# A third form of a layer-1 visit, with 416 columns, for experts with 385 to 416 tokens

## The chip, the cores and the metric

The kernel runs on one NeuronCore of a Trainium2 chip. The metric is the device time of one execution in microseconds (us). Three runs of the kernel before took 746.73, 748.33 and 749.57 us: the median is 748.33 us.

## What is computed

Attention with input and forget gates (16 heads of 768 positions, 40 wide) gives 1536 rows of 320 numbers. Then come two layers of experts. In the first, a router sends each row to its two best of 8 experts; in the second each row goes through all 4. The core of the reference is:

```python
x = attention(q, k, v, i_gate, f_gate, o_gate)             # 1536 x 320
top2 = two best of (x @ w_gate + log1p(exp(x @ w_noise)) * noise)
for e in range(8):                                         # layer 1
    for k in range(2):
        mask = top2[:, k] == e
        h = np.maximum(x[mask] @ w1[e], 0.0)               # 320 -> 1024
        out[mask] += top2_w[mask, k, None] * (h @ w2[e])   # 1024 -> 320
for e in range(4):                                         # layer 2
    h = np.maximum(x @ w1[e], 0.0)
    out += p[:, e:e + 1] * (h @ w2[e])
```

The rows of an expert in layer 1 are called its tokens here. 3072 tokens go to 8 experts, 384 each on average. The attention and the router of the reference, worked out on its inputs (seed 0), give experts 0 to 7 these numbers of tokens: 376, 381, 395, 394, 356, 387, 373, 410.

## The kernel before

**Stages.** Attention comes first, then the router, then layer 1, then layer 2. There is no scheduler: each engine has its own program, written out by hand, and the engines meet at semaphores. Nothing but the order of the lines decides what stands where.

**A visit.** In layer 1 an expert is a "visit": its tokens, at most 512 (four tiles of 128), lie as columns in `x_hi`, `x_lo` and `x_end`. All big products are made of float32r pieces, a high and a low part for each operand. A visit has 8 steps, one for each 128 of the 1024 hidden values. In step s TensorE makes

- `mm1(s)`, the function `up`: 8 products with the first matrix into `pH`, whose moving operand has as many columns as the visit has tokens in its tiles (512 or 384 before);
- `mm2(s)`, the function `down`: three products for each tile with 128 hidden columns as the stationary operand and 320 moving columns, into `pY`, one accumulator for each tile.

Between them ScalarE makes `h_hi` (relu, L574), and VectorE makes `h_lo` (L846), both over all 512 columns whatever the visit. `mm1(s + 1)` stands ahead of `mm2(s)` in TensorE's program, so that the two engines have its time for `h_hi` and `h_lo`. The engines also split the next expert's weights into high and low parts (`w_hi` L520, `w_lo` L682), and TensorE transposes the next expert's rows (`prep`).

**Two forms.** VectorE counts once per execution which experts have more than 384 tokens (`tiles`, L801). TensorE's program has a loop of 4 rounds, each with 2 visits (q = 0 and q = 1, since the buffers alternate). At a round's start it loads the two counts (L1192). For each visit it branches (L1170) to one of two bodies, which are both written out in the program: a form with four tiles (512 columns) and one with three (384 columns). The other engines run the same code in any visit. A visit beyond the eighth, for an expert with more than 512 tokens, stands in a second loop that this input doesn't enter.

**Size of the code.** In TensorE's program every product is two instructions, one that loads the stationary operand and one that multiplies. By the order of the built program a body with four tiles is 176 products (96 in `down`, 64 in `up`, 16 transposes) and 21 other instructions, 373 in all; one with three tiles is 152 products and 21 others, 325 in all. The loop of layer 1 has two of each and some 15 instructions of its own: about 1,411. The whole of TensorE's program is about 6,400 instructions, with attention's float32 products counted twice as they stand in the trace.

Of the kernel before, what the change touches and what calls it, by code (L numbers as in the profile page):

```python
# [12 lines left out]
ALU = mybir.AluOpType  # L13
# [5 lines left out]
P = 128  # L19
# [7 lines left out]
NT = N // P  # L27
E1, E2, FF = 8, 4, 1024
SLOT = 512
# [9 lines left out]
MUST = E1  # L39
ST = SLOT // P  # L40
HALF = BLOCK // 2
V2 = BLOCKS * E2
STEPS = NF
ROUNDS1 = {4: (0,), 5: (1,), 6: (2,)}
# [8 lines left out]
SPAN = 2048  # L53
# [4 lines left out]
def build(nc, qk_t, kv_n, o_n, i_g, f_g, wg, wn, noise, w1, w2, probs, out):  # L58
# [8 lines left out]
    with ExitStack() as ctx:  # L67
        def sem(name):
            return ctx.enter_context(nc.semaphore(name))

        def sb(name, shape, dt=F32, scope=ctx):
            return scope.enter_context(nc.sbuf_tensor(name, shape, dt))
# [7 lines left out]
        def weight_tiles(n, scope):  # L80
# [11 lines left out]
        iota8 = sb("iota8", [P, E1])  # L92
        bases = sb("bases", [P, E1 * NT])
        thr_slot = sb("thr_slot", [P, E1, N // SLOT - 1])
        thr_tile = sb("thr_tile", [1, E1])
        over_base = sb("over_base", [P, E1])
        over_even = sb("over_even", [1, OVER // 2, 2])
        over_no = sb("over_no", [P, OVER + 1])
# [11 lines left out]
        dest = sb("dest", [P, 2, NT], U32)  # L110
        eid = sb("eid", [1, OVER + 1], I32)
        tiles = sb("tiles", [1, E1], I32)
        in_use = sb("in_use", [1, OVER])
        counts = sb("counts", [1, 1], I32)
        rowid = sb("rowid", [P, RT], U32)
# [5 lines left out]
        consts = sem("consts")  # L121
# [17 lines left out]
        wh_done, wl_done, h_mm, y_mm, hh_done, hl_done, tr_mm, xh_done, xl_done = (  # L139
            [sem(f"{n}{layer}") for layer in (1, 2)]  # L140
            for n in ("wh_done", "wl_done", "h_mm", "y_mm", "hh_done", "hl_done", "tr_mm", "xh_done", "xl_done"))
        layer1_mm, layer1_out, rt_tiles = (sem(n) for n in ("layer1_mm", "layer1_out", "rt_tiles"))
# [72 lines left out]
        A, incl, pos = (sb(n, [P, E1, NT], F32, rt) for n in ("A", "incl", "pos"))  # L215
# [45 lines left out]
        def step(v, s):  # L261

            return v * STEPS + s

        def out_tile(t):

            row = (t % B) * S + (t // B) * P
            return out[row:row + P, :]
# [7 lines left out]
        def _(sp):  # L276
# [101 lines left out]
            for tt in range(BT):  # L378
                sp.wait_ge(y_added, BT * (V2 - 1) + tt + 1 + ADD_CREDIT)
                sp.dma_start(out_tile(BT * (BLOCKS - 1) + tt), acc[(BLOCKS - 1) % 2][:, tt, :]).then_inc(stored_last, 16)  # L380
# [5 lines left out]
        def _(pool):  # L386
# [26 lines left out]
            def count_up(tile, pattern, base=0, lanes=0):  # L413
                pool.iota(tile, pattern=pattern, base=base, channel_multiplier=lanes, allow_small_or_imprecise_dtypes=True).then_inc(consts, 1)
# [7 lines left out]
            count_up(row_of[:, :, :], [[SPAN, E1], [P, ST]])  # L422
            count_up(tile_of[:, :, :], [[0, 2], [1, NT]])
            count_up(thr_slot[:, :, :], [[SPAN, E1], [SLOT, N // SLOT - 1]], base=SLOT)
            count_up(thr_tile[:, :], [[SPAN, E1]], base=SLOT - P)
            count_up(over_base[:, :], [[SPAN, E1]], base=SLOT)
            count_up(over_no[:, :], [[1, OVER + 1]])
            count_up(over_even[:, :, :], [[2, OVER // 2], [0, 2]])
# [68 lines left out]
        def _(act):  # L497
# [62 lines left out]
            def prep(layer, n, par, col, rounds=(0, 1, 2)):  # L560

                for k in rounds:
                    act.wait_ge(tr_mm[layer], 3 * n + k + 1 + (3 if layer == 0 else 0))
                    src = pT[k % 2]
                    cols = (SLOT, HALF)[layer]
                    r = slice(0, P) if k < 2 else slice(0, HB)
                    act.activation(XH[par][r, k, bass.ds(col, cols)], src[r, 0:cols], ACT.Copy).then_inc(xh_done[layer], 1)  # L567
                    if k == 2:
                        act.activation(XC[par][HB:P, bass.ds(col, cols)], src[HB:P, 0:cols], ACT.Copy).then_inc(xh_done[layer], 1)
# [23 lines left out]
            for half in range(2):  # L593
                c = slice(half * HALF, (half + 1) * HALF)
                for k in range(3):
                    act.wait_ge(tr_mm[0], 3 * half + k + 1)
                    src = pF[half][k]
                    r = slice(0, P) if k < 2 else slice(0, HB)
                    act.activation(XH[0][r, k, c], src[r, 0:HALF], ACT.Copy).then_inc(xh_done[0], 1)
                    if k == 2:  # L600
                        act.activation(XC[0][HB:P, c], src[HB:P, 0:HALF], ACT.Copy).then_inc(xh_done[0], 1)
            act.wait_ge(ys_clear, 16 * (V1 - MUST))
# [15 lines left out]
            for hb in range(2):  # L618
                prep(1, hb, 0, hb * HALF)
            for b in range(BLOCKS):  # L620
                def pair2(j, final):
                    for q in range(2):
                        w = b * E2 + 2 * j + q
                        for s in range(STEPS):
# [3 lines left out]
                            if s in ROUNDS2 and q == 0 and b + 1 < BLOCKS:  # L628
                                prep(1, 2 * (b + 1) + j, (b + 1) % 2, j * HALF, ROUNDS2[s])

# [9 lines left out]
        def _(dve):  # L640
            count = [0]
# [147 lines left out]
            for n in range(2 * NT):  # L789
                k, t = n // NT, n % NT  # L790
# [7 lines left out]
            dve.sem_inc(wl_done[0], 1)  # L798
            dve.memset(f32(XH[0][HB:P, 2, :]), 0.0)
            last = incl[:, :, NT - 1]  # L800
            dve.tensor_tensor(tiles[:, :], incl[0:1, :, NT - 1], thr_tile[:, :], ALU.is_gt).then_inc(rt_tiles, 1)  # L801
            some = [P, E1, N // SLOT - 1]
            rlink(dve.tensor_tensor(over[:, :, :], last.unsqueeze(2).to_broadcast(some), thr_slot[:, :, :], ALU.is_gt))
            rlink(dve.tensor_reduce(more[:, :], over[:, :, :], AX.X, ALU.add))
# [154 lines left out]
        def _(pe):  # L959
# [88 lines left out]

            pe.wait_ge(y_chain, 4 * PAIRS // B)
            pe.wait_ge(in_router, 8 * 16)  # L1050
            pe.wait_ge(consts, 23)

            def logits(b):

# [60 lines left out]
            def up(layer, s, par, xpar, cols, at=0, inc=True, ready=None):  # L1115

                r = slice(at, at + cols)
                o = pH[s % 2][:, r]
                fs = slice(s * P, (s + 1) * P)
                for k in range(2):  # L1120
                    if ready:
                        ready(k)
                    pe.matmul(o, W1H[par][:, k, fs], XH[xpar][:, k, r], start=(k == 0), stop=False)  # L1123
                    pe.matmul(o, W1H[par][:, k, fs], XL[xpar][:, k, r], start=False, stop=False)  # L1124
                    pe.matmul(o, W1L[par][:, k, fs], XH[xpar][:, k, r], start=False, stop=False)  # L1125
                if ready:
                    ready(2)
                pe.matmul(o, W3[par][:, fs], XH[xpar][:, 2, r], start=False, stop=False)  # L1128

                ins = pe.matmul(o, W3[par][:, fs], XC[xpar][:, r], start=False, stop=True)  # L1130
                if inc:
                    ins.then_inc(h_mm[layer], 1)

            def down(s, at, f, par, y):

                hh, hl = HH[s % 2][:, at:at + P], HL[s % 2][:, at:at + P]
                wh, wl = W2H[par][:, f * XD:(f + 1) * XD], W2L[par][:, f * XD:(f + 1) * XD]
                pe.matmul(y[:, 0:XD], hh, wh, start=(f == 0), stop=False)  # L1138
                pe.matmul(y[:, 0:XD], hh, wl, start=False, stop=False)  # L1139
                return pe.matmul(y[:, 0:XD], hl, wh, start=False, stop=(f == NF - 1))  # L1140

            def visit1(v, j, q, count):

                def mm1(s):
                    pe.wait_ge(hl_done[0], step(v, s) - 2 + 1 + H_CREDIT)
                    up(0, s, q, q, count * P, ready=s == 0 and (lambda k: pe.wait_ge(xl_done[0], 3 * v + 4 + k)))

                def mm2(s):
                    pe.wait_ge(hl_done[0], step(v, s) + 1 + H_CREDIT)
                    if s == 0:  # L1150
                        pe.wait_ge(wl_done[0], PIECES * (v + 1))
                    for tt in range(count):
                        if s == 0:
                            pe.wait_ge(y_copied[tt // 2], 2 * v + tt % 2 - 2 + 1 + COPY_CREDIT)
                        ins = down(s, tt * P, s, q, pY[tt])
                    ins.then_inc(y_mm[0], 1)

                pe.wait_ge(wl_done[0], PIECES * v + 3)
                mm1(0)
                for s in range(STEPS):  # L1160
                    if s + 1 < STEPS:
                        mm1(s + 1)
                    mm2(s)
                    if s + 1 in ROUNDS1:
                        if s + 1 == min(ROUNDS1):
                            pe.wait_ge(xin[1 - q], 16 * ST * (j + 1))
                        prep(0, v + 1, xrows[1 - q], ROUNDS1[s + 1])

            def visit_by_count(v, j, q, have):
                with pe.If(have > 0):  # L1170
                    visit1(v, j, q, 4)
                with pe.Else():
                    visit1(v, j, q, 3)

            for n in range(2):
                pe.sem_inc(y_copied[n], COPY_CREDIT)
# [12 lines left out]
            ins.then_inc(over_inv, 1)  # L1189
            pe.wait_ge(rt_tiles, 1)  # L1190
            with pe.Fori(0, MUST // 2) as j:
                have = [pe.value_load(tiles[0:1, bass.ds(2 * j + q, 1)], min_val=0, max_val=1) for q in range(2)]  # L1192
                for q in range(2):
                    visit_by_count(2 * j + q, j, q, have[q])
            pe.wait_ge(over_rows, 1)
# [2 lines left out]
            with pe.If(used > MUST):  # L1198
                with pe.Fori(MUST // 2, V1 // 2) as j:
                    with pe.If(used > 2 * j):  # L1200
                        for q in range(2):
                            visit1(2 * j + q, j, q, 4)
            pe.wait_ge(y_mm[0], STEPS * used + YMM_CREDIT)
            pe.sem_inc(layer1_mm, 1)
            pe.sem_inc(y_mm[1], YMM_CREDIT)
# [93 lines left out]
```

## Time and profile before

| | |
|---|---|
| median of 3 runs | 748.33 us |
| the profiled execution | 751.69 us |
| its span (first to last instruction) | 749.6 us |
| TensorE (PE) busy | 677.4 us, 90% |
| VectorE (DVE) busy | 399.5 us, 53% |
| ScalarE (ACT) busy | 287.1 us, 38% |
| GpSimd (POOL) busy | 100.6 us, 13% |
| mean granted TensorE clock | 0.960 |

The profiled execution is one run with its own time: 2.1 us of it lie outside the span. A busy share is an average over all stages. Idle time of an engine costs only where another engine, or the end of the kernel, waits for it.

### The profile page before, as it was taken

The numbers are of one execution on the slowest core, as the hardware profiler recorded it, in microseconds if no ns is written. First come the engines' busy times: TensorE is split into PE (matmuls) and PEld (weight loads), VectorE is DVE, ScalarE is ACT, GpSimd is POOL, SyncE is SP. The second block draws the span as 40 slices with busy tenths as digits, with TensorE's granted clock in tenths as the row PEclk, the third lists the DMA queues.
The fourth block names the chain that finished last, engine by engine and source line by source line (L and its number), as shares of the span: only waits on it lengthen the run. The fifth ranks groups of instructions, "written<-read, shape, count | busy, mean of one in ns | idle before, by whom it ended". The sixth has DMA issues, their size and how long they took to land.

```text
span 749.6 us, 11050 instructions
## 1 busy us (share of the span) xinstructions
PE 677.4 (90%) x4028; PEld 606.8 (81%) x4030; DVE 399.5 (53%) x667; ACT 287.1 (38%) x470; POOL 100.6 (13%) x137
## 2 busy tenths in 40 slices
PE   2999944689999999999639999999999999999997
PEld 2889612689898898898638898898888988998887
DVE  7677578456445365365235545545554554454522
ACT  6644520345435345345214333333342332432311
POOL 5433303220210210200060200201200001000000
PEclk9999975699999999999969999999999999999999
DMA  7667793446445355350156342352442423423000
GB/s 209 153 146 179 217 332 87 110 133 193 127 121 166 105 166 177 105 154 35 38 175 188 114 129 85 106 154 92 134 120 63 126 84 114 146 67 88 0 0 35
DMA packets 32566, 93.12 MB, mean 124 GB/s; under 512 B 4848, under 2 KB 14832, under 8 KB 32528
## 3 DMA queue, kind: packets, MB, share of 16 engines
q1 hardware_dynamic: 25040, 76.23, 34.8%
q0 software_dynamic: 3264, 11.15, 5.3%
q10 hardware_dynamic: 4224, 5.24, 1.9%
q8 instruction: 24, 0.39, 0.2%
q14 instruction: 14, 0.11, 0.0%
HBM read 79.49 MB, written 13.11 MB: 124 GB/s over the span
## 4 chain that ended last, share of the span: by engine, by line
PE 85%; DVE 6%; issue 3%; POOL 2%; DMA 1%; ACT 1%; another core or an unknown queue 1%; DVEq 0%; ACTq 0%; POOLq 0%
PE pY L1138 12%; PE pY L1140 12%; PE pY L1139 12%; PE pH L1123 9%; PE pH L1124 9%; PE pH L1125 9%; PE pH L1130 4%; PE pH L1128 4%; PE psS L974 3%; PE psYa L1027 3%; PE pT L1100 1%; PE psYa L1040 1%; PE psF L1061 1%; DVE h_lo L846 1%; PE psD L984 1%
## 5 line engine op out<-in xcount | busy, mean ns | idle before, releaser
L574 ACT ACTIVATE h_hi<-pH 128x512 fp32r<-128x512 f32 x160 | 95.7, 598 | 297.9 <-PE pH L1130 286.9
L846 DVE SCALAR_TENSOR_TENSOR h_lo<-pH,h_hi 128x512 fp32r<-128x512 f32 x160 | 110.5, 691 | 177.1 <-ACT h_hi L574 171.1
L1138 PE MATMUL pY<-w_hi,h_hi 128*128 128x320 f32 x608 | 189.8, 312 | 8.4 <-DVE h_lo L846 8.0
L1140 PE MATMUL pY<-w_hi,h_lo 128*128 128x320 f32 x608 | 188.3, 310 | 0.0
L1139 PE MATMUL pY<-w_lo,h_hi 128*128 128x320 f32 x608 | 188.2, 309 | 0.0
L1123 PE MATMUL pH<-x_hi,w_hi 128*128 128x512 f32 (+2 forms) x324 | 127.7, 394 | 9.6 <-issue 9.6
L1138 PEld LDWEIGHTS pY<-w_hi,h_hi 128*128 128x128 f32 x608 | 114.6, 188 | 18.2 <-issue 11.4
L1124 PE MATMUL pH<-x_lo,w_hi 128*128 128x512 f32 (+2 forms) x324 | 124.4, 384 | 0.0
L1125 PE MATMUL pH<-x_hi,w_lo 128*128 128x512 f32 (+2 forms) x324 | 123.9, 382 | 0.0
L682 DVE TENSOR_TENSOR w_lo<-stage,w_hi 128x1024 fp32r<-128x1024 f32 (+1 forms) x79 | 107.1, 1357 | 25.3 <-ACT w_hi L520 25.2
L1139 PEld LDWEIGHTS pY<-w_lo,h_hi 128*128 128x128 f32 x608 | 114.6, 189 | 4.1
L1140 PEld LDWEIGHTS pY<-w_hi,h_lo 128*128 128x128 f32 x608 | 114.6, 188 | 0.0
L520 ACT ACTIVATE w_hi<-stage 128x1024 fp32r<-128x1024 f32 (+1 forms) x80 | 92.7, 1161 | 0.6 <-DMA stage<-in_w 0.6
L1123 PEld LDWEIGHTS pH<-x_hi,w_hi 128*128 128x128 f32 x324 | 62.1, 192 | 17.7 <-issue 11.4
L1125 PEld LDWEIGHTS pH<-x_hi,w_lo 128*128 128x128 f32 x324 | 61.9, 191 | 11.0
L1124 PEld LDWEIGHTS pH<-x_lo,w_hi 128*128 128x128 f32 x324 | 62.2, 192 | 6.0
L1128 PE MATMUL pH<-x_hi,w_end 128*128 128x512 f32 (+2 forms) x162 | 61.8, 381 | 0.0
L1130 PE MATMUL pH<-x_end,w_end 128*128 128x512 f32 (+2 forms) x162 | 61.7, 381 | 0.0
L460 POOL DMA_INDIRECT xrows<-rows_by_token,rowid x36 | 34.8, 968 | 186.4 <-PE pT L1102 147.2
L567 ACT ACTIVATE x_hi<-pT 128x512 fp32r<-128x512 f32 (+5 forms) x42 | 20.8, 504 | 60.7 <-PE pT L1100 36.3
L486 POOL DMA_INDIRECT G<-results_by_slot,dest x20 | 19.1, 957 | 165.3 <-DVE xrows L874 98.8
L1128 PEld LDWEIGHTS pH<-x_hi,w_end 128*128 128x128 f32 x162 | 30.9, 190 | 5.6
(222 smaller groups left out, 609.0 us busy)
## 6 DMA issues: line engine op xcount, KB each, us to landing
stage<-in_w SPq DMA_DIRECT2D x40, 640.0 KB, 3.9
stage<-in_w SPq DMA_DIRECT2D x40, 512.0 KB, 3.6
stage<-in_w SPq DMA_DIRECT2D x40, 256.0 KB, 3.9
results_by_slot<-acc ACTq DMA_DIRECT2D x8, 640.0 KB, 3.4
qk<-in_qk_t SPq DMA_DIRECT2D x16, 240.0 KB
kv<-in_kv_n SPq DMA_DIRECT2D x8, 480.0 KB
results_by_slot<-acc SPq DMA_DIRECT2D x6, 640.0 KB, 9.4
og<-in_o_n SPq DMA_DIRECT2D x2, 960.0 KB, 9.4
```

Source lines behind the costliest of these rows:

```text
L520: act.activation(hi, src, ACT.Copy).then_inc(wh_done[layer], 1)
L574: act.activation(HH[s % 2][:, :], pH[s % 2][:, :], ACT.Relu).then_inc(hh_done[layer], 1)
L682: dve.tensor_tensor(lo, src, f32(hi), ALU.subtract).then_inc(wl_done[layer], 1)
L846: dve.scalar_tensor_tensor(out=HL[s % 2][:, :], in0=pH[s % 2][:, :], scalar=0.0, in1=f32(HH[s % 2][:, :]), op0=ALU.max, op1=ALU.subtract). ...
L1123: pe.matmul(o, W1H[par][:, k, fs], XH[xpar][:, k, r], start=(k == 0), stop=False)
L1124: pe.matmul(o, W1H[par][:, k, fs], XL[xpar][:, k, r], start=False, stop=False)
L1125: pe.matmul(o, W1L[par][:, k, fs], XH[xpar][:, k, r], start=False, stop=False)
L1128: pe.matmul(o, W3[par][:, fs], XH[xpar][:, 2, r], start=False, stop=False)
L1130: ins = pe.matmul(o, W3[par][:, fs], XC[xpar][:, r], start=False, stop=True)
L1138: pe.matmul(y[:, 0:XD], hh, wh, start=(f == 0), stop=False)
L1139: pe.matmul(y[:, 0:XD], hh, wl, start=False, stop=False)
L1140: return pe.matmul(y[:, 0:XD], hl, wh, start=False, stop=(f == NF - 1))
```

## The change

The count per expert becomes 0, 1 or 2: one for more than 384 tokens and one more for over 416. TensorE's program gets a third body per visit, with four tiles in `down` as before and 416 columns in `up`; it is taken when the count is 1. ScalarE's and VectorE's work of a visit stays as it is, over 512 columns, and so do the loads. VectorE makes one small instruction more, once, and GpSimd one more table of thresholds, at the start.

```diff
+FEW = 32
...
-        thr_tile = sb("thr_tile", [1, E1])
+        thr_tile = sb("thr_tile", [1, 2, E1])
...
-            count_up(thr_tile[:, :], [[SPAN, E1]], base=SLOT - P)
+            count_up(thr_tile[:, 0, :], [[SPAN, E1]], base=SLOT - P)
+            count_up(thr_tile[:, 1, :], [[SPAN, E1]], base=SLOT - P + FEW)
...
-            dve.tensor_tensor(tiles[:, :], incl[0:1, :, NT - 1], thr_tile[:, :], ALU.is_gt).then_inc(rt_tiles, 1)
+            rlink(dve.tensor_tensor(fuller[:, :, :], incl[0:1, :, NT - 1].unsqueeze(1).to_broadcast([1, 2, E1]), thr_tile[:, :, :], ALU.is_gt))
+            dve.tensor_tensor(tiles[:, :], fuller[:, 0, :], fuller[:, 1, :], ALU.add).then_inc(rt_tiles, 1)
...
-            def visit1(v, j, q, count):
+            def visit1(v, j, q, count, cols):
...
-                    up(0, s, q, q, count * P, ready=s == 0 and (lambda k: pe.wait_ge(xl_done[0], 3 * v + 4 + k)))
+                    up(0, s, q, q, cols, ready=s == 0 and (lambda k: pe.wait_ge(xl_done[0], 3 * v + 4 + k)))
...
             def visit_by_count(v, j, q, have):
                 with pe.If(have > 0):
-                    visit1(v, j, q, 4)
+                    with pe.If(have > 1):
+                        visit1(v, j, q, ST, SLOT)
+                    with pe.Else():
+                        visit1(v, j, q, ST, SLOT - P + FEW)
                 with pe.Else():
-                    visit1(v, j, q, 3)
+                    visit1(v, j, q, ST - 1, SLOT - P)
...
-                have = [pe.value_load(tiles[0:1, bass.ds(2 * j + q, 1)], min_val=0, max_val=1) for q in range(2)]
+                have = [pe.value_load(tiles[0:1, bass.ds(2 * j + q, 1)], min_val=0, max_val=2) for q in range(2)]
```

How it moves TensorE's instructions is seen at two places. The first is the head of layer 1's loop, up to the first body, in the kernel before:

```order
L1191 UNCONDITIONAL_BRANCH
L1191 ISA
L1192 TENSOR_LOAD tiles
L1192 ISA x3
L1192 TENSOR_LOAD tiles
L1192 ISA x2
L1170 COMPARE_AND_BRANCH
L1158 ISA
L1145 ISA
L1146 ISA
L1123 MATMUL pH0<-x_hi0,w1_hi0 128x512
```

and now:

```order
L1199 TENSOR_LOAD tiles
L1199 ISA x3
L1199 TENSOR_LOAD tiles
L1199 ISA x2
L1174 COMPARE_AND_BRANCH
L1175 COMPARE_AND_BRANCH
L1162 ISA
L1149 ISA
L1150 ISA
L1127 MATMUL pH0<-x_hi0,w1_hi0 128x512
```

There is a second comparison, and the body with 512 columns still comes first. The second place is where the bodies of the first visit of a round (q = 0) end. Before, the last products of the three-tile body are followed by the branch of the second visit:

```order
L1138 MATMUL pY2<-w2_hi0,h_hi1 128x320
L1139 MATMUL pY2<-w2_lo0,h_hi1 128x320
L1140 MATMUL pY2<-w2_hi0,h_lo1 128x320
L1172 UNCONDITIONAL_BRANCH
L1170 COMPARE_AND_BRANCH
L1158 ISA
```

Now the body with 416 columns stands between the other two, and ends ahead of the three-tile body:

```order
L1142 MATMUL pY3<-w2_hi0,h_hi1 128x320
L1143 MATMUL pY3<-w2_lo0,h_hi1 128x320
L1144 MATMUL pY3<-w2_hi0,h_lo1 128x320
L1177 UNCONDITIONAL_BRANCH
L1162 ISA
L1149 ISA
L1150 ISA
L1127 MATMUL pH0<-x_hi0,w1_hi0 128x384
```

So each visit has 373 more instructions in the program, and the loop has about 2,157 in place of 1,411. The order of what is executed in a visit is the same as before.

## Rows read from the trace of the kernel before

**Rows 1.** The page: busy time by engine, and one DMA queue (packets, MB, share)

```profile
PE 677.4 (90%) x4028; PEld 606.8 (81%) x4030; DVE 399.5 (53%) x667; ACT 287.1 (38%) x470; POOL 100.6 (13%) x137
...
q8 instruction: 24, 0.39, 0.2%
```

**Rows 2.** Windows, visits 2 and 4: us, PE busy (count), clock, DMA share, GB/s

```profile
194.30:225.20 30.90, 30.80 (x176) 1.00 0.45 136
...
257.10:281.80 24.70, 24.02 (x152) 1.00 0.55 162
```

**Rows 3.** Timeline of TensorE: start, duration; steps with 512 and 384 columns

```profile
199.99 0.40 PE L1123 MATMUL pH<-x_hi,w_hi 128*128 128x512 f32 x1
...
201.86 0.30 PE L1138 MATMUL pY<-w_hi,h_hi 128*128 128x320 f32 x1
...
281.90 0.39 PE L1123 MATMUL pH<-x_hi,w_hi 128*128 128x512 f32 x1
...
283.71 0.39 PE L1123 MATMUL pH<-x_hi,w_hi 128*128 128x512 f32 x1
...
149.35 0.34 PE L1123 MATMUL pH<-x_hi,w_hi 128*128 128x384 f32 x1
...
150.74 0.31 PE L1138 MATMUL pY<-w_hi,h_hi 128*128 128x320 f32 x1
```

**Rows 4.** Timeline: first `mm2` of visits 4 and 6; ScalarE and VectorE in visit 5

```profile
260.73 0.41 PE L1138 MATMUL pY<-w_hi,h_hi 128*128 128x320 f32 x1 [0.50 <-DVE h_lo L846]
...
317.26 0.41 PE L1138 MATMUL pY<-w_hi,h_hi 128*128 128x320 f32 x1 [0.97 <-DVE h_lo L846]
...
283.91 0.60 ACT L574 ACTIVATE h_hi<-pH 128x512 fp32r<-128x512 f32 x1 [0.97 <-PE pH L1130]
...
284.54 0.69 DVE L846 SCALAR_TENSOR_TENSOR h_lo<-pH,h_hi 128x512 fp32r<-128x512 f32 x1 [1.46 <-ACT h_hi L574]
```

**Rows 5.** Timeline of TensorE: the first product of visits 1, 2 and 4

```profile
168.97 0.43 PE L1123 MATMUL pH<-x_hi,w_hi 128*128 128x384 f32 x1 [2.43 <-issue]
...
194.40 0.49 PE L1123 MATMUL pH<-x_hi,w_hi 128*128 128x512 f32 x1 [0.83 <-issue]
...
257.19 0.44 PE L1123 MATMUL pH<-x_hi,w_hi 128*128 128x384 f32 x1 [0.67 <-issue]
```

**Rows 6.** Visits' branches: count, ns min/median/max; in 131:140, 140:200, 200:369

```profile
L1170 PEldq COMPARE_BRANCH  x1: 462/462/462, 133.5 to 133.5; - x1
...
L1170 PEldq COMPARE_BRANCH  x2: 80/1816/3551, 165.0 to 194.0; - x2
...
L1170 PEldq COMPARE_BRANCH  x9: 77/173/208, 223.4 to 367.1; - x9
```

**Rows 7.** DMA queues: instruction packets in 131:181, all queues in 181:368, instruction in 368:749.6

```profile
q8 instruction: 6, 0.10, 0.7%
...
q1 hardware_dynamic: 4014, 15.85, 28.8%
q0 software_dynamic: 960, 3.28, 6.6%
q10 hardware_dynamic: 3168, 3.93, 5.7%
q14 instruction: 1, 0.01, 0.0%
...
q8 instruction: 13, 0.21, 0.2%
```

**Rows 8.** Timeline of the start of visit 0, and a small VectorE instruction

```profile
134.34 0.68 PE L1123 MATMUL pH<-x_hi,w_hi 128*128 128x384 f32 x1 [1.85 <-issue]
...
143.68 0.63 PE L1138 MATMUL pY<-w_hi,h_hi 128*128 128x320 f32 x1 [3.85 <-DVE h_lo L846]
...
122.20 0.15 DVE L801 TENSOR_TENSOR tiles<-incl,thr_tile 1x8 int32<-1x8 f32 x1
...
139.24 0.18 DVE L888 COPY part<-psL 128x24 f32<-128x24 f32 x1 [5.78 <-remote]
```

More of the change, by code:

```diff
@@ L112, in build @@
         tiles = sb("tiles", [1, E1], I32)
+        fuller = sb("fuller", [1, 2, E1])
         in_use = sb("in_use", [1, OVER])
@@ L1050, in _ @@
             pe.wait_ge(in_router, 8 * 16)
-            pe.wait_ge(consts, 23)
+            pe.wait_ge(consts, 24)
             def logits(b):
@@ L1201, in _ @@
                         for q in range(2):
-                            visit1(2 * j + q, j, q, 4)
+                            visit1(2 * j + q, j, q, ST, SLOT)
             pe.wait_ge(y_mm[0], STEPS * used + YMM_CREDIT)
```

## The prediction

> **What bounds the kernel now.** I read the page first: TensorE is busy for 677.4 of 749.6 us, and no other engine passes 53% [rows 1]. [...] The third view is the start of each visit: that is where TensorE stands still [rows 4, 5, 8]. The fourth is TensorE's branches and the queue that brings its instructions [rows 6, 7]. [...]
>
> **Which visits change.** The counts 395, 394, 387 and 410 lie between 385 and 416, those of the other experts are below 385, and none is above 416. So visits 2, 3, 5 and 7 go from 512 to 416 columns, and the body with 512 columns is never run.
>
> **The gain.** The eight products of a step with 512 columns take 1.87 us from start to start (199.99 to 201.86) in visit 2 and 1.81 us (281.90 to 283.71) in visit 5; the mean is 0.230 us for one. With 384 columns they take 1.39 us (149.35 to 150.74), 0.174 us for one [rows 3]. That is 0.056 us for 128 columns, and in a straight line 0.042 us for the 96 columns that go. Four visits of 8 steps of 8 products are 256 products: **10.8 us**. [...]
>
> Some of it comes back as waits. With 384 columns, the first `mm2` of visits 4 and 6 waits 0.50 and 0.97 us for `h_lo` [rows 4]. In visit 5, with 512, `h_hi` starts at 283.91 and `h_lo` ends at 285.23, 0.3 us before the sixteen products of `mm1(0)` and `mm1(1)` make way for it (281.90 + 16 x 0.226 = 285.5) [rows 3, 4]. With 416 columns these sixteen end 16 x 0.042 = 0.67 us earlier, at 284.85, but `h_hi` waits for eight of them only and starts at most 0.34 us earlier. That makes `h_lo` late by 0 to 0.4. I take 0.3 us for each of the four visits, **1.2 us** (ends: 0, and 4 x 0.67 = 2.7). In later steps a step with three tiles, shorter still, is kept up with, so nothing is late there. Products less waits: **-9.6 us**.
>
> **Small terms.** VectorE's second instruction for the counts costs about 0.15 us by its like, with a wait for the first [rows 8]. It runs ten microseconds before TensorE loads the counts, behind gathers that TensorE waits for: 0, and 0.2 if that cover were gone. The second comparison of a visit costs 0.1 us or so by the shortest branches of rows 6, in four visits; in those of q = 1 TensorE has products queued. Nothing more than 0.2 us, taken as 0. GpSimd's table comes in the first 10 us, ahead of a wait for ScalarE: 0.
>
> **The code itself.** This is where I see the price. TensorE's program isn't there from the start. The instruction queue brings it in 24 packets, 0.39 MB in all [rows 1], which for about 6,400 instructions is one packet for some 250 to 260 instructions. Six packets come in the first round of layer 1's loop, none in the 187 us of the other three rounds (no row of q8 among the queues), and 13 after it [rows 7]. The loop of 1,411 instructions is 5.5 packets long: it was fetched once and stayed. The new loop is 2,157 instructions, 8.4 packets, so it lies over nine or ten of them. Whether so much stays, no row shows; the trace shows seven packets that did (six, and the one that was there at the entry).
>
> What a jump to code that isn't there costs, the trace does show. Of the branches ahead of the visits one took 3551 ns, that of the entry 462, the others at most 208 [rows 6]. The long one is that from the first round's visit 0 to visit 1's body, over a body that had not been run, and behind it TensorE stood still for 2.43 us [rows 5]; its queued products had covered the rest. At a jump back to the loop's head TensorE already stands still for 0.83 and 0.67 us, with the code there [rows 5]: nothing would cover a fetch, and it costs 3.55 - 0.17 = 3.4 us in full.
>
> My forecast is that the new loop doesn't stay whole: what is fetched at its end takes the place of its head. From both sides the cost of this is 0 (all stays) and a fetch at every jump, below. Between them I take the middle one, that the packets of the head, and the one behind it, are lost in each round:
>
> - Entry: visit 0 has three tiles, and its body now begins 746 instructions behind the head instead of 373, three packets on instead of one or two. It isn't there in any case, however much stays. +3.1 us (3.55 less the 0.46 that this branch takes now) [rows 6]. TensorE waits 3.85 us for `h_lo` a little later, which might hide it; but VectorE was itself held until 139.24 [rows 8], when TensorE's first sixteen products had been made, so I count it in full (ends 0 and 3.1).
> - Three jumps back to the head: 3 x 3.4 = 10.2 us, less what it saves at the start of visits 4 and 6, where VectorE's lateness (0.50 and 0.97) is then covered: **+8.7 us**.
> - Visit 2 goes from the head to the body with 416 columns, which begins in the next packet and has never been run. Ends 0 and 3.4, and I take **+2.4** as at visit 1.
> - The jump to visit 1's body costs 2.43 us already, and no more now.
>
> Sum: -9.6 + 3.1 + 8.7 + 2.4 = **+4.6 us**. Against the profiled execution's 751.69 us that is 756.3; that one lies 3.4 us above the median of the runs, and on the median 748.33 it gives **753 us**. This case's own range is 747 to 758.
>
> [...]
>
> **The rivals.**
>
> - *All stays* (faster). The store holds ten packets or more; only the entry is dearer: -9.6 + 3.1 = -6.5, **742 us**, and 739 if the entry is hidden too. For it: nothing was evicted in the kernel before, and no row shows a limit. Against: the rest of the program was brought in piece by piece, 13 packets behind layer 1, as for a store that is small beside it. It decides at one question, whether any q8 packet comes in rounds 2 to 4. Chance 0.28.
> - *Nothing stays* (slower). The oldest packet is always replaced, and a round needs nine or ten: every jump over a body misses. Beyond the entry that is 8.7 us for the jumps back, some 2.4 to 3.4 us at each of three heads (8), and 2.4 at each of the three jumps from the first visit of a pair to the second (7): -9.6 + 3.1 + 24 = +17 us, 766; with half of the jumps served by the fetch ahead **761 us**. Chance 0.26.
> - *My forecast*, some packets lost: 0.38, **753 us**.
> - *The change doesn't act*: if the counts were others than I worked out, the visits would still have 512 columns and only the code would be longer, 0 to +15 us. Chance 0.03. Something else, 0.05.
>
> **How the numbers follow.** A measurement of this kernel can tell some 0.5%, 3.7 us, from no change: 744.6 to 752.1 us. *All stays* is faster but for a tail (0.26). My forecast splits: a little over half of it above 752, the rest within. *Nothing stays* is slower in nearly all. Together: faster 0.28, same 0.25, slower 0.47. The range leaves out the best of *all stays* and the worst of *nothing stays*: 740 to 764.
>
> **What would show it.** Products with 416 columns should start 0.188 us apart, and the first `mm2` of those visits should wait up to 0.3 us more. If I am right, the instruction queue has packets between visit 2 and visit 7, as many as TensorE's stops: TensorE stands for about 4 us ahead of visits 2, 4 and 6 with "issue" as the cause, the branch at the loop's end takes 3.5 us in place of 0.2, and visit 0 starts 3 us later. If no such packet comes, the forecast is wrong by its largest term and the gain stands. If the stops are also within pairs, ahead of visits 3, 5 and 7, the third case holds. Four steps could each be wrong by themselves: the straight line between 384 and 512 columns, the exposure at the entry, which packets are replaced, and the size of the store.

## The result: 2.2% slower, by the size of the code

The changed kernel takes 763.28 us (median of 5 runs, 761.69 to 767.65) and the kernel before 746.73 us in the same series (743.95 to 749.57). The ratio is 1.0224 with a 95% interval of 1.0193 to 1.0255: **16.5 us slower**. 753 us was forecast, 4.6 us slower. The direction held, and so did the cause, a loop of code that no longer stays whole. The forecast size was about a quarter of what came.

**The page** of the changed kernel: TensorE is busy for 675.4 us, hardly less than before, and the instruction queue brought 51 packets, where it was 24 [rows 1].

```profile
span 765.6 us, 11057 instructions
...
PE 675.4 (88%) x4029; PEld 616.8 (81%) x4030; DVE 400.0 (52%) x668; ACT 287.5 (38%) x470; POOL 100.3 (13%) x138
...
q8 instruction: 51, 0.84, 0.5%
```

**The instruction queue** by stretch, as in [rows 7]: the first round of layer 1's loop (131 to 195 us), the other three (195 to 386), and all that follows:

```profile
q8 instruction: 7, 0.11, 0.7%
...
q8 instruction: 26, 0.43, 1.0%
...
q8 instruction: 13, 0.21, 0.2%
```

Before, the middle stretch had none. Now it has 26, almost nine in each round, and a round lies over nine to ten packets: from the second round on, nearly all of its code is fetched as if it had never been there. After the loop all is as before, 13 packets.

**The start of visits 0 to 4 and 6** in the timeline of TensorE (start, duration, what it does, idle time before it). Before, there were 1.85 us ahead of visit 0, and the stops of [rows 5] ahead of 1, 2 and 4:

```profile
139.47 0.68 PE L1127 MATMUL pH<-x_hi,w_hi 128*128 128x384 f32 x1 [6.09 <-issue]
...
168.90 0.44 PE L1127 MATMUL pH<-x_hi,w_hi 128*128 128x384 f32 x1 [2.58 <-issue]
...
195.87 0.45 PE L1127 MATMUL pH<-x_hi,w_hi 128*128 128x416 f32 x1 [1.27 <-issue]
...
227.63 0.71 PE L1127 MATMUL pH<-x_hi,w_hi 128*128 128x416 f32 x1 [3.28 <-issue]
...
266.78 0.68 PE L1127 MATMUL pH<-x_hi,w_hi 128*128 128x384 f32 x1 [9.19 <-issue]
...
330.90 0.68 PE L1127 MATMUL pH<-x_hi,w_hi 128*128 128x384 f32 x1 [9.20 <-issue]
```

The stops ahead of visits 4 and 6 are the large ones. "issue" says that the engine waited for nothing that the profile shows: no semaphore and no data, its program didn't go on. The program's own branches show why. They are the outer branch of a visit (L1174), the one between 512 and 416 columns (L1175), and the one at the loop's end (L1198), with count and ns (min/median/max):

```profile
L1174 PEldq COMPARE_BRANCH  x8: 77/1820/4404, 134.7 to 356.1; - x8
...
L1175 PEldq COMPARE_BRANCH  x4: 330/336/3968, 195.1 to 356.2; - x4
...
L1198 PEldq COMPARE_BRANCH  x3: 231/5237/5265, 193.2 to 320.1; - x3
```

Taken one by one, the branch L1174 ahead of visit 4 and the branch L1175 ahead of visit 3 are:

```profile
L1174 PEldq COMPARE_BRANCH  x1: 3647/3647/3647, 262.8 to 262.8; - x1
...
L1175 PEldq COMPARE_BRANCH  x1: 3968/3968/3968, 223.3 to 223.3; - x1
```

The jump back to the loop's head takes 5.2 us in two of three rounds, where 0.23 is the price with the code there, as in the first round. Behind it, the jump from the head to the three-tile body, now 746 instructions on, misses again (the code is not there and has to be fetched; the instruction queue has two packets between 262 and 266.5 us): 3.65 us ahead of visit 4 and 3.56 ahead of visit 6. The two together leave TensorE standing for 9.2 us.

**The windows** of the products themselves (start:end, us, PE busy and count, clock, DMA share, GB/s) are visit 3, with 416 columns, and visits 4 and 6, with three tiles as before:

```profile
227.60:257.60 30.00, 29.73 (x176) 0.95 0.42 122
266.70:293.00 26.30, 26.12 (x152) 0.90 0.42 124
330.80:357.50 26.70, 26.50 (x153) 0.89 0.39 110
```

Visit 4 cut in pieces, from inside the stop on:

```profile
262.00:266.70 4.70, 0.00 (x0) 0.50 0.06 15
266.70:270.00 3.30, 3.22 (x10) 0.50 0.02 5
270.00:272.00 2.00, 2.00 (x9) 0.57 0.00 0
272.00:293.00 21.00, 20.90 (x137) 1.00 0.53 155
```

Visit 4 took 24.70 us at a clock of 1.00 [rows 2] and now takes 26.30 at 0.90. The granted clock was 0.50 in the last 4.70 us of the stop of 9.19 us and back at 1.00 only from 272 us on, so a part of the visit ran at 0.50. Its first product lasts 0.68 us, where it was 0.44 [rows 5]. That is a second price of the two long stops, and the forecast had left it out.

**The gain is there.** In a step of visit 2, six products of 416 columns lie between the start of the third (211.71) and that of `down` (212.83): 0.187 us for one, where 0.188 was forecast.

```profile
211.71 0.35 PE L1129 MATMUL pH<-x_hi,w_lo 128*128 128x416 f32 x1
...
212.83 0.31 PE L1142 MATMUL pY<-w_hi,h_hi 128*128 128x320 f32 x1
```

### The profile page after: what moved, and what is told of

Read it like the earlier page. It is cut to its first block, busy times and chain, and to the rows that moved or that the text cites. A ratio compares the mean times of both kernels' runs of the same rounds, so it can differ in the third digit from the quotient of the medians.

```text
span 765.6 us, 11057 instructions
## 1 busy us (share of the span) xinstructions
PE 675.4 (88%) x4029; PEld 616.8 (81%) x4030; DVE 400.0 (52%) x668; ACT 287.5 (38%) x470; POOL 100.3 (13%) x138
## 4 chain that ended last, share of the span: by engine, by line
PE 83%; DVE 7%; issue 6%; ACT 1%; DMA 1%; POOL 1%; DVEq 0%; ACTq 0%; POOLq 0%
PE pY L1142 12%; PE pY L1144 11%; PE pY L1143 11%; PE pH L1127 9%; PE pH L1128 9%; PE pH L1129 9%; PE pH L1132 4%; PE pH L1134 4%; PE psS L978 3%; PE psYa L1031 3%; PE pT L1104 1%; PE psYa L1044 1%; PE psF L1065 1%; PE psD L988 1%; DVE h_lo L850 1%
## 5 line engine op out<-in xcount | busy, mean ns | idle before, releaser
L1127 PE MATMUL pH<-x_hi,w_hi 128*128 128x512 f32 (+3 forms) x324 | 127.6, 394 | 34.4 <-issue 33.0
L1128 PE MATMUL pH<-x_lo,w_hi 128*128 128x512 f32 (+3 forms) x324 | 124.1, 383 | 0.0
L1129 PE MATMUL pH<-x_hi,w_lo 128*128 128x512 f32 (+3 forms) x324 | 123.3, 381 | 0.0
L1127 PEld LDWEIGHTS pH<-x_hi,w_hi 128*128 128x128 f32 x324 | 63.8, 197 | 41.3 <-issue 36.5
L1129 PEld LDWEIGHTS pH<-x_hi,w_lo 128*128 128x128 f32 x324 | 63.8, 197 | 8.1
L1128 PEld LDWEIGHTS pH<-x_lo,w_hi 128*128 128x128 f32 x324 | 64.1, 198 | 4.3
L1132 PE MATMUL pH<-x_hi,w_end 128*128 128x512 f32 (+3 forms) x162 | 61.4, 379 | 0.0
L1134 PE MATMUL pH<-x_end,w_end 128*128 128x512 f32 (+3 forms) x162 | 61.2, 378 | 0.0
```

## The experiments

Theory 1: the place where TensorE's fetched instructions are kept (the store) doesn't hold the new loop. Theory 2: the shorter products or the steps around them are the trouble. Theory 3: the nested branch or the changed count is.

### two_forms: without the body for 512 columns

```diff
-                with pe.If(have > 0):
-                    with pe.If(have > 1):
-                        visit1(v, j, q, ST, SLOT)
-                    with pe.Else():
-                        visit1(v, j, q, ST, SLOT - P + FEW)
+                with pe.If(have > 0):
+                    visit1(v, j, q, ST, SLOT - P + FEW)
```

> The changed kernel without its body for 512 columns: a visit with more than 384 tokens always takes the body with 416 columns, so for an expert with more than 416 tokens the columns beyond would be left out (this input has none). The loop has 1,411 instructions again. Theory 1, the size of the loop's code (the oldest packet is replaced when the store is full): the loss goes and the gain shows, 24 instruction packets as before, 9 to 11 us below the kernel before (about 737 to 738). Theory 2, the shorter products or the steps around them are themselves slower (waits for h_lo, an awkward number of columns): it stays slow, 755 to 763. Theory 3, the nested branch and the changed count cost the time, not the size: the gain as in theory 1, so this run alone doesn't part them.

Measured: 737.52 us, ratio to before 0.9861 (0.982 to 0.9901), **9.9 us faster** than the 747.38 of its series. 24 packets. In its profile, the page's queue, the start of visit 4, the first `mm2` of visit 5, and the window of visit 4:

```profile
q8 instruction: 24, 0.39, 0.2%
...
253.81 0.43 PE L1127 MATMUL pH<-x_hi,w_hi 128*128 128x384 f32 x1 [0.68 <-issue]
...
281.76 0.41 PE L1142 MATMUL pY<-w_hi,h_hi 128*128 128x320 f32 x1 [0.33 <-DVE h_lo L850]
...
253.80:278.30 24.50, 24.20 (x153) 1.00 0.55 164
```

Theory 2 falls. The gain of the edit by itself is 9.9 us, where 9.6 was forecast; the wait for `h_lo` in a visit with 416 columns is 0.33 us, as taken (0.3).

### same_columns: the third body, but with 512 columns

```diff
-                        visit1(v, j, q, ST, SLOT - P + FEW)
+                        visit1(v, j, q, ST, SLOT)
```

> The changed kernel with 512 columns in its third body too: the same branches and the same 2,157 instructions in the loop, and not a product shorter. Theory 1: the loss alone, 51 packets, about 10 us above the changed kernel (771 to 775) and 25 to 28 us above the kernel before. Theory 2 (shorter products are the trouble): as the kernel before, 745 to 749.

Measured: 773.52 us, ratio 1.0338 (1.0284 to 1.0391), 26.1 us above the 747.38 of before, with 51 packets. Not a product is shorter or longer than before, and the loss alone is left. The start of visit 4 has the same stop:

```profile
272.50 0.69 PE L1127 MATMUL pH<-x_hi,w_hi 128*128 128x384 f32 x1 [9.30 <-issue]
```

So the change is a gain of 9.9 us and a loss of 26.1. The difference is 16.2, and 16.5 was measured.

### pad_491, pad_335, pad_391: the kernel before, with products that are never run

Nothing of the change is in these. At the end of each round of the kernel before stand N products that a branch always skips (245, 167 and 195, two instructions each, with one for a branch):

```diff
-                have = [pe.value_load(tiles[0:1, bass.ds(2 * j + q, 1)], min_val=0, max_val=1) for q in range(2)]
+                have = [pe.value_load(tiles[0:1, bass.ds(2 * j + q, 1)], min_val=0, max_val=2) for q in range(2)]
                 for q in range(2):
                     visit_by_count(2 * j + q, j, q, have[q])
+                with pe.If(have[0] > 1):
+                    for n in range(N):
+                        pe.matmul(pY[n % 4][:, :], iotaP[:, :], keep_busy, start=True, stop=True)
```

> The kernel before with 245 products (491 instructions with the branch) at the end of each round that are never run. The loop has 1,902 instructions, 7.4 packets, and no branch within a visit is new. [...] Theory 3 (the nested branch): as the kernel before, plus 0.2 us a round, 746 to 748. [...]

> As pad_491 with fewer unused instructions: the loop has 1,746 instructions, 6.8 packets. [...]

> As pad_335 with 56 unused instructions more: 1,802 in the loop, 7.0 packets, but a round now reaches into one packet more. [...]

| kernel | instructions in the loop | q8 packets | time, us | ratio to before (95%) |
|---|---|---|---|---|
| before | 1,411 | 24 | 747.38, 748.73 | |
| pad_335 | 1,746 | 25 | 747.28 | 0.9988 (0.996 to 1.0017) |
| pad_391 | 1,802 | 52 | 785.63 | 1.0493 (1.0465 to 1.0522) |
| pad_491 | 1,902 | 53 | 782.86 | 1.0493 (1.0437 to 1.0549) |

**56 instructions that are never run cost 38 us.** That is an edge, not a slope: a cost in step with the length beyond 1,411 would be some 24 us for pad_335, an estimate from the 35.5 us of pad_491, and pad_335 costs nothing. Both pad_335 and pad_391 fetch seven packets in the first round; in the other three, pad_335 fetches none and pad_391 28. So the loop of 1,746 instructions stays and that of 1,802 doesn't, as theory 1 has it. Theory 3 falls as the cause of the fetches, since no visit has a new branch here and the count is the old one. So does a limit well above 1,802 instructions. The start of visit 4 in pad_335 and in pad_391, and then the branch over the unused products (L1195) and the one back to the head (L1191) in pad_391:

```profile
250.93 0.43 PE L1123 MATMUL pH<-x_hi,w_hi 128*128 128x384 f32 x1 [0.94 <-issue]
```

```profile
278.25 0.68 PE L1123 MATMUL pH<-x_hi,w_hi 128*128 128x384 f32 x1 [11.86 <-issue]
...
L1195 PEldq COMPARE_BRANCH  x4: 3640/4998/5357, 190.3 to 401.6; - x4
...
L1191 PEldq COMPARE_BRANCH  x4: 79/4852/6468, 194.1 to 406.8; - x4
```

Both miss, one behind the other: a stop of 11.9 us. My own estimates were 8.5 us for it and 770 to 777 us for pad_491, too low by 6 to 13; pad_391 came out just above the 775 to 785 that I took for it.

### unused_last: the three bodies in another order

```diff
-                with pe.If(have > 0):
-                    with pe.If(have > 1):
-                        visit1(v, j, q, ST, SLOT)
-                    with pe.Else():
-                        visit1(v, j, q, ST, SLOT - P + FEW)
-                with pe.Else():
-                    visit1(v, j, q, ST - 1, SLOT - P)
+                with pe.If(have < 2):
+                    with pe.If(have > 0):
+                        visit1(v, j, q, ST, SLOT - P + FEW)
+                    with pe.Else():
+                        visit1(v, j, q, ST - 1, SLOT - P)
+                with pe.Else():
+                    visit1(v, j, q, ST, SLOT)
```

> The changed kernel with its three bodies in another order, 416, 384, 512 in place of 512, 416, 384: the same instructions, the same loop of 2,157, and the body that is never run at the end of each visit. Theory 1: it still doesn't fit (some 46 packets), but the entry's branch is as near as before (3 to 4 us less), and the head's miss isn't followed by a second one at a body far behind it, so single stops of 3 to 5 us in place of those of 9: 752 to 762, between the kernel before and the changed one. Rival, every jump costs the same wherever it leads: 763 as the changed kernel.

Measured: 774.92 us, ratio 1.0342 (1.0312 to 1.0372), slower than the changed kernel and not faster, with 48 packets, two more than I had estimated. The expectation was wrong. The double miss isn't gone; it has moved from the head to the end of the round, where the jump over the last unused body is followed by the jump back. The first products of visits 4, 5 and 6 in its timeline:

```profile
264.74 0.44 PE L1127 MATMUL pH<-x_hi,w_hi 128*128 128x384 f32 x1 [0.87 <-issue]
...
291.84 0.71 PE L1127 MATMUL pH<-x_hi,w_hi 128*128 128x416 f32 x1 [2.48 <-issue]
...
333.68 0.68 PE L1127 MATMUL pH<-x_hi,w_hi 128*128 128x384 f32 x1 [12.04 <-issue]
```

Visit 4 found its code there, visits 5 and 7 pay a single miss of 2.5 us that the changed kernel didn't have, and visit 6 a double one of 12.0. The first round is dearer too. The stop ahead of visit 1 is 6.52 us (2.58 in the changed kernel), behind two jumps of 3.56 and 3.88 us, and that ahead of visit 2 is 5.77 (1.27), behind a jump back of 4.66 us. The entry is 2.8 us cheaper (3.25 for 6.09), as expected. A loop that is too long can't be mended by the order of its bodies, or at least not by this one.

### two_loops, two_loops_near: the whole computation with loops that fit

Every count of tokens is served here. VectorE writes a flag, whether no expert has more than 416 tokens, and TensorE takes one of two whole loops.

```diff
+            with pe.If(none > 0):
+                all_visits(SLOT - P + FEW)
+            with pe.Else():
+                all_visits(SLOT)
```

In `all_visits(cols)` a visit with more than 384 tokens has `cols` columns, and there are two bodies a visit.

> Computes everything, for any counts. One flag says whether any expert has more than 416 tokens; TensorE runs one of two whole loops, one with bodies for 416 and 384 columns, the other with 512 and 384. The program is longer than that of the change (two loops of 1,411 instructions each), but no loop is. Theory 1: 25 or 26 instruction packets, none in rounds 2 to 4, 8 to 10 us below the kernel before (737 to 739). If the whole program's length mattered and not the loop's: no faster than the kernel before.

Measured: 739.73 us, ratio 0.9875 (0.9845 to 0.9905), 25 packets; 737 to 739 was expected. The program is longer than the changed kernel's, and the loop is short: it is the loop that counts.

two_loops_near turns round the two bodies of the second visit, so that visit 1 (three tiles, as visit 0) is reached without a jump:

```diff
-                with pe.If(have > 0):
-                    visit1(v, j, q, ST, cols)
-                with pe.Else():
-                    visit1(v, j, q, ST - 1, SLOT - P)
+                if q == 0:
+                    ...
+                else:
+                    with pe.If(have < 1):
+                        visit1(v, j, q, ST - 1, SLOT - P)
+                    with pe.Else():
+                        visit1(v, j, q, ST, cols)
```

> As two_loops, with the bodies of the second visit of a round in the order three tiles, four tiles. The three-tile bodies of visits 0 and 1 then follow each other, and the code of visit 1 is reached in sequence and not by a jump over a body that has never run. Theory 1: the stop of 2.3 us ahead of visit 1 goes, and nothing else changes: 2 to 2.5 us below two_loops_again, no fetch more (25 packets). Rival, that stop has another cause (the split weights or the rows of visit 1 come late): no change, and the stop stays under another name.

> two_loops once more, on the chip of the kernel it is compared with: 737 to 741, the stop ahead of visit 1 at 2.3 us.

Measured: 733.95 us, ratio **0.9827 (0.9793 to 0.986)**, beside 737.94 us and 0.9853 (0.9813 to 0.9893) for two_loops_again. The intervals overlap, so 4.0 us between the medians is not shown to be a difference. The profile shows the part that was meant. First visit 1 of two_loops_again, then of two_loops_near, whose first product (160.71) follows the last one of visit 0 with no stop, and whose first `mm2` waits a little longer:

```profile
165.30 0.44 PE L1131 MATMUL pH<-x_hi,w_hi 128*128 128x384 f32 x1 [2.20 <-issue]
```

```profile
160.71 0.34 PE L1131 MATMUL pH<-x_hi,w_hi 128*128 128x384 f32 x1
...
164.30 0.41 PE L1146 MATMUL pY<-w_hi,h_hi 128*128 128x320 f32 x1 [0.62 <-DVE h_lo L854]
```

So this stop of 2.2 us, 2.43 in the kernel before [rows 5], was a fetch. This is the fastest version here, 12.7 us below the 746.69 us of the kernel before in its series.

## Why the prediction was wrong in its size

**Which visits change, and the gain: right.** 416 columns were run in visits 2, 3, 5 and 7. TensorE sets the pace there, as the window of visit 2 in [rows 2] shows, so its shorter products shorten the kernel: -9.6 us was forecast, -9.9 measured (two_forms). The straight line between 384 and 512 columns holds. Of the small terms the second comparison (L1175) took 0.34 us in visit 2, not 0.1; it is part of the 0.4 us of that visit below. Two figures of the prediction don't come out of its own numbers, and neither moved the forecast: 6,400 instructions in 24 packets are 267 a packet, not 250 to 260 (the trace of before has eight packets in layer 2 from 397 to 551 us; 848 products, two instructions each, and a few other instructions lie over the seven steps between them, so some 250 a packet is an estimate from it), and *nothing stays* with half of its 15 us at the heads and within the pairs gives 758 us, not 761.

**The cause and the direction: right.** The loop of 5.5 packets stayed, that of 8.4 does not, and the queue shows it where the prediction said that it would.

**The step that failed** is "between them I take the middle one, that the packets of the head, and the one behind it, are lost in each round". What is lost is nearly everything: 26 packets in three rounds. The rival "nothing stays", which gave 761 to 766 us, is the nearest to what happened. Its total is near by luck in part: it spread the cost over nine jumps beyond the entry, where the trace shows five misses (two jumps back, the two bodies behind them, and the second body of visit 3), and it had nothing for the clock. No row or run shows that a fetch ahead serves half of the jumps, as its 761 us has it. In layer 2 of the kernel before packets do come while TensorE works, eight of them in a stretch of 153.37 us (397.31 to 550.68) with 152.33 busy. But of the nine jumps in the changed kernel four took 0.23 to 0.34 us, and the other five took 3.56 to 5.27: those were not served. By the profiles of the changed kernel and of two_forms, whose stops are 2.46 us (visit 0), 2.53, 0.83, none, 0.68, none and 0.67, the loss is made of these:

| place | forecast, us | measured, us |
|---|---|---|
| entry, visit 0 | 3.1 | 6.09 - 2.46 = 3.6 |
| jump back and first body, visit 2 | 3.4 + 2.4 | 1.27 - 0.83 = 0.4 |
| second body, visit 3 | 0 | 3.3 |
| jump back and first body, visit 4 | 2.9 | 9.19 - 0.68 = 8.5 |
| jump back and first body, visit 6 | 2.4 | 9.20 - 0.67 = 8.5 |
| lower clock behind the stops | 0 | 1.8 and 2.1 in visits 4 and 6, 1.4 in visit 3 |

(The jumps back were 3.4 us each, less 0.5 and 0.97 at visits 4 and 6.) Visit 2 costs nearly nothing, since at the end of the first round the head is still there (the jump back takes 0.23 us). From then on the jump back costs 5.0 us and not 3.4, and the jump to the next body misses as well. The forecast had priced one miss by the one long branch that the trace shows, and had put the second one, right behind it at visits 4 and 6, at nothing.

For the last row, from first product to first product of the next visit, visits 4 and 6 take 24.44 and 24.45 us in two_forms, at a clock of 1.00, and 26.23 and 26.56 us here: 1.8 and 2.1 us more. Visit 3 was some 1.4 us longer too: from its first product to that of visit 4, less the stop, it takes 30.0 us here at a clock of 0.95 and 28.6 in two_forms (224.54 to 253.81, less 0.68).

**The exposure at the entry** was taken in full and was: before, TensorE's wait of 3.85 us for `h_lo` [rows 8] seemed able to hide it. In no profile of the kernels after it, pad_491 and pad_335 among them, does that wait come, though they start as the kernel before does. It seems to have belonged to that one execution, which stood 3.4 us above the median. What held VectorE until 139.24 us is not settled.

**The sum of the parts.** The stops (24.4 us) and the clock (5.3) add up to 29.7 us, and the profiled executions of two_forms and the changed kernel have spans 25.8 us apart (739.8 and 765.6), as have the medians. In these two profiles the router's last group of products starts at 136.60 and at 132.61, so 4.0 us of the difference lie ahead of layer 1 and have the other sign. The edit isn't needed for that: two_loops and two_loops_again are one and the same kernel, run on two chips, and there the group starts at 136.74 and 132.53. It differs from one execution, or one chip, to another. The clock goes with it: the first 40 us of two_forms and of two_loops have a mean of 0.87, those of the changed kernel and of two_loops_again 1.00.

```profile
0.00:40.00 40.00, 26.27 (x156) 0.87 0.57 152
```

```profile
0.00:40.00 40.00, 26.18 (x203) 1.00 0.65 175
```

(First two_forms, then the changed kernel.) What stays open is the share of the parts in a median execution: both profiled ones are the slowest of their series, 4.2 and 4.4 us above the median.

**How many are held, and which goes.** The edge between pad_335 and pad_391 is shown, by the packets of the instruction queue in the loop's first round and in its other three (stretches in us):

| kernel | instructions in the loop | first round | other three | whole page |
|---|---|---|---|---|
| before | 1,411 | 6 (131 to 195) | 0 (195 to 368) | 24 |
| pad_335 | 1,746 | 7 (131 to 187) | 0 (187 to 362) | 25 |
| pad_391 | 1,802 | 7 (134 to 195) | 28 (195 to 408) | 52 |
| pad_491 | 1,902 | 7 (131 to 190) | 28 (190 to 403) | 53 |
| changed kernel | 2,157 | 7 (131 to 195) | 26 (195 to 386) | 51 |
| unused_last | 2,157 | 8 (133 to 194) | 22 (194 to 396) | 48 |

In pad_335 seven packets came and stayed, eight with the one that was there at the entry, an estimate that counts as the prediction did for the seven of the kernel before. With 56 instructions more nearly all is fetched anew in each round. That agrees with theory 1, but which packet goes when a new one comes, and how many are held beyond the eight that stayed, no run shows. In unused_last, with as many instructions as the changed kernel, 22 packets came and not 26, so the order of the bodies counts too.

## What to carry to other kernels

Count the instructions of a loop before giving it another body, used or not. Here a loop of 1,746 TensorE instructions stays and one of 1,802 is fetched anew in every round, with stops of 2 to 12 us at the places where it jumps to code that is gone. In pad_335, the longest loop here that stayed, that is seven packets fetched in the first round and the one there at the entry, of some 250 instructions each by the estimate above. A variant that is chosen once per execution belongs outside the loop, as a second loop (two_loops, 739.73 us), not inside as a third body (763.28 us). In a profile the sign is idle time put down to "issue" at a branch, with packets in the instruction queue in a round that has run before.

## What the hardware did that I had not expected

- The edge lies within 56 instructions: 1,746 instructions cost nothing (747.28 us) and 1,802 cost 5% (785.63 us), with the same work done.
- Two misses in a row stop TensorE for far longer than a single one that queued products cover in part (at visit 3 the branch took 3.97 us and the stop was 3.28): 8.8 to 12.0 us at a round's start, and 6.5 within a pair (unused_last), against 2.1 to 3.3. The second branch of two took up to 6.5 us by itself (pad_391).
- Behind the stops of 9.19 and 9.20 us in the changed kernel TensorE's granted clock was 0.50 at first, and visits 4 and 6 ran at a mean of 0.90 and 0.89, for 1.8 and 2.1 us more. Behind the stop of 3.28 us visit 3 ran at a mean of 0.95, for 1.4 us more.
